# Setting up the distance tables of an attention kernel: far tests and tables divided over GpSimd and ScalarE, the branch flag computed behind the near distances, and two score maxima ahead of the branch

**Profile.** One profiled execution on the slowest core, in us unless ns is written; L12 is line 12 of the kernel. 1 busy time (PEld: TensorE's weight loads), 2 busy tenths in 40 slices (PEclk: granted clock), 3 DMA queues, 4 the chain that ended last, 5 costly groups with the idle time before them and its releaser, 6 DMA issues.

```text
span 625.0 us, 9581 instructions
## 1 busy us (share of the span) xinstructions
PE 611.5 (98%) x2998; PEld 500.2 (80%) x2998; DVE 442.0 (71%) x968; ACT 357.2 (57%) x788; POOL 465.4 (74%) x601
## 2 busy tenths in 40 slices
PE   7899999999999999999999999999999999999997
PEld 5567788888878888878888888888888888888885
DVE  6784776667877777642222299888888898888885
ACT  5653455556755556532222377667776666777664
POOL 6888798888778888776776676667666766676672
PEclk9899999999999999999999999999999999999999
DMA  9646447522121211012333300000010000100001
GB/s 219 182 123 186 111 126 209 151 63 73 39 72 39 68 34 35 4 46 93 101 102 101 102 1 2 0 1 1 1 69 0 2 0 1 68 2 0 2 0 68
DMA packets 63320, 38.97 MB, mean 62 GB/s; under 512 B 8480, under 2 KB 57632, under 8 KB 63264
## 3 DMA queue, kind: packets, MB, share of 16 engines
q1 hardware_dynamic: 61664, 37.51, 20.8%
q10 hardware_dynamic: 1600, 0.79, 0.5%
HBM read 34.08 MB, written 3.15 MB: 60 GB/s over the span
## 4 chain that ended last, share of the span: by engine, by line
PE 91%; DVE 4%; DMA 2%; issue 1%; ACT 1%; POOL 1%; SPq 0%; DVEq 0%
PE ps L697 41%; PE ps L727 39%; PE ps L627 3%; PE ps L611 2%; PE ps L640 1%; PE ps L594 1%; DMA arena<-in_k_dram 1%; PE ps L655 1%; PE ps L653 1%; PE ps L654 1%; DVE arena L1099 1%; DMA counts<-in_sizes_dram 1%; POOL arena L515 0%; DVE k_stack L1111 0%; DVE arena L1188 0%
## 5 line engine op out<-in xcount | busy, mean ns | idle before, releaser
L697 PE MATMUL ps<-xT_hi,wi_lo 128*128 128x512 f32 x384 | 152.4, 397 | 0.0
L697 PE MATMUL ps<-xT_lo,wi_hi 128*128 128x512 f32 x384 | 150.2, 391 | 0.0
L697 PE MATMUL ps<-xT_hi,wi_hi 128*128 128x512 f32 x384 | 149.9, 390 | 0.2 <-DVE g_lo L1167 0.2
L489 POOL TENSOR_TENSOR wi_lo<-w_raw,wi_hi 128x512 fp32r<-128x512 f32 x96 | 124.4, 1295 | 7.9
L501 POOL TENSOR_TENSOR wo_lo<-w_raw,wo_hi 128x512 fp32r<-128x512 f32 x94 | 122.3, 1301 | 7.8
L484 POOL TENSOR_SCALAR wi_hi<-w_raw 128x512 fp32r<-128x512 f32 x96 | 59.9, 624 | 47.9 <-PE ps L697 46.0
L499 POOL TENSOR_SCALAR wo_hi<-w_raw 128x512 fp32r<-128x512 f32 x94 | 59.8, 636 | 45.2 <-PE ps L727 45.2
L1167 DVE TENSOR_TENSOR g_lo<-ps,g_hi 128x512 fp32r<-128x512 f32 x93 | 63.9, 687 | 33.0 <-ACT g_hi L935 32.7
L935 ACT ACTIVATE g_hi<-ps 128x512 fp32r<-128x512 f32 x93 | 56.1, 604 | 53.5 <-DVE ps L1159 47.4
L697 PEld LDWEIGHTS ps<-xT_hi,wi_hi 128*128 128x128 f32 x384 | 72.2, 188 | 15.0 <-issue 0.9
L697 PEld LDWEIGHTS ps<-xT_lo,wi_hi 128*128 128x128 f32 x384 | 72.1, 188 | 14.3 <-issue 0.2
(11 more groups left out here) (95 smaller groups left out, 1152.6 us busy)
## 6 DMA issues: line engine op xcount, KB each, us to landing
w_raw<-in_moe_w_in_dram SPq DMA_DIRECT2D x32, 256.0 KB, 2.9
w_raw<-in_moe_w_out_dram SPq DMA_DIRECT2D x32, 256.0 KB, 3.1
arena<-in_k_dram SPq DMA_DIRECT2D x59, 64.0 KB, 2.3
arena<-in_q_dram SPq DMA_DIRECT2D x56, 64.0 KB, 2.4
arena<-in_v_dram SPq DMA_DIRECT2D x12, 256.0 KB, 3.9
out_dram<-arena SPq DMA_DIRECT2D x12, 256.0 KB, 2.2
arena<-in_v_dram SPq DMA_DIRECT2D x10, 192.0 KB, 3.4
arena<-in_k_dram SPq DMA_DIRECT2D x3, 448.0 KB, 5.1
```

What stands on the lines that cost most here:

```text
L489: pool.tensor_tensor(wi_lo[:, n % 2], w_raw[:, n % NF, 0:512], wi_hi[:, n % 2].bitcast(F32), ALU.subtract).then_inc(wi_lo_done, 1)
L697: mm = pe.matmul(dst, ws[:, n % 2, w], xs[:, kd, tok], start=i == 0, stop=i == 3 * KD - 1)
```

**Timings so far.**

| | before |
|---|---|
| time, median of 3 runs | 627.1 us (626.36 to 627.4) |
| time of the profiled execution | 627.1 us |
| its span in the profile | 625.0 us |
| TensorE busy in the span | 611.5 us (98%) |
| VectorE, ScalarE, GpSimd busy | 442.0, 357.2, 465.4 us |
| chain that ended last, by engine | TensorE 91%, VectorE 4%, DMA 2% |

**Computes.**

```python
scores = (q @ k.T) / sqrt(64)                 # 2 batches, 8 heads, 768 tokens, head size 64
rel = pos[:, None] - pos[None, :]
is_global = pos[None, :] < n_global           # 8, read at run time
is_local = (rel >= 0) & (rel < n_local)       # 96, read at run time
dist = where(is_global & ~is_local, n_local, abs(rel))
scores = where(is_global | is_local, scores - slope[head] * dist, -1e9)
a = exp(scores - max(scores)); a = a / (sum(a) + 1e-9)
x = a @ v                                     # to 1536 tokens x 512
h = x @ w_in;  g = maximum(0.01 * h, h);  x = g @ w_out           # 512 -> 2048 -> 512
h = x @ w_in2; g = P(h) / (Q(h) + 1e-6);  out = g @ w_out2        # cubic P, quadratic Q in |h|
```

**Change tried.** The four VectorE instructions on the near distances now come before the three that make the flag, and the first two pairs' maxima come before VectorE reads the flag. The two tests and the maximum for the 256 far columns go from VectorE to GpSimd (with one more GpSimd instruction that copies the integer grid to floats, and an addition in place of the maximum); VectorE keeps the last far instruction. Of the eight near tables GpSimd makes five and ScalarE three, ahead of the branch (before: all eight on GpSimd, behind the branch). Of the eight far tables ScalarE makes six, one pair's step earlier, and GpSimd the last two. Two loads are issued earlier: queries of tile 1 ahead of the values of tile 0, and the first weights ahead of the values of tile 1. TensorE does one filler product instead of three before its branch.

```diff
--- before.py
+++ after.py
@@ -40,7 +40,10 @@
     W = 2 * P
     COUNTS_DONE = 4
     NEAR_DONE = COUNTS_DONE + 4
-    DISTANCES_DONE = NEAR_DONE + 4
+    DISTANCES_DONE = NEAR_DONE + 1
+    NEAR_BY_POOL = (0, 2, 4, 6, 7)
+    NEAR_BY_ACT = (1, 3, 5)
+    FAR_BY_ACT = KD - 1
     LATE = 2 * STEPS - 4
     EARLY_WEIGHTS = 7
     assert H * D == DM and NGLOB + REACH == P and FIRST == NF
...
@@ -361,10 +367,10 @@
 
             load_queries(0, 0, first_qk_in)
             load_queries(0, 2)
+            load_queries(1)
             load_values(0)
-            load_queries(1)
+            load_weights_in(0, 0)
             load_values(1)
-            load_weights_in(0, 0)
             sp.dma_start(coef[:, 0:6], coefficients.partition_broadcast(P)).then_inc(coef_in, 16)
             load_weights_in(0, 1)
             sp.wait_ge(flag_done, 1)
@@ -386,7 +392,8 @@
                 load_values(TIL + 1)
                 load_weights(0, 5)
                 load_weights(0, 6)
-                sp.wait_ge(table_done, H)
+                sp.wait_ge(table_done, 2 * FAR_BY_ACT)
+                sp.wait_ge(last_tables_done, H - 2 * FAR_BY_ACT)
                 for j in range(AHEAD + 2, PAIRS):
                     i, hp = divmod(j, KD)
                     load_raw(j)
...
@@ -524,10 +535,19 @@
                 pool.tensor_tensor(xT_lo[:, hp, i * P:(i + 1) * P], early_x(j), hi.bitcast(F32), ALU.subtract
                                    ).then_inc(early_x_done, 1)
 
-            def make_first_tables(hp):
-                for h in (2 * hp, 2 * hp + 1):
-                    pool.tensor_scalar(tables[0][:, h], tmp[2][:, 0:P], -SLOPES[h] / SCALE, 1.0,
-                                       ALU.mult, ALU.mult).then_inc(first_table_done, 1)
+            far = slice(P, 3 * P)
+            beyond, others, steps = (x[:, far] for x in tmp[3:6])
+
+            def near_table(h):
+
+                pool.tensor_scalar(tables[0][:, h], tmp[2][:, 0:P], -SLOPES[h] / SCALE, 1.0,
+                                   ALU.mult, ALU.mult).then_inc(near_by_pool, 1)
+
+            def far_table(h):
+
+                pool.wait_ge(setup, DISTANCES_DONE)
+                pool.tensor_scalar(tables[1][:, h], tmp[2][:, far], -SLOPES[h] / SCALE, 1.0,
+                                   ALU.mult, ALU.mult).then_inc(last_tables_done, 1)
 
             def step(n, attend):
 
@@ -542,16 +562,28 @@
                     split_v(j)
                     scale_p(j)
 
+            pool.wait_ge(iota_done, 8)
+            pool.tensor_scalar(steps, rel[:, far], 1.0, 1.0, ALU.mult, ALU.mult).then_inc(far_tests, 1)
+            pool.wait_ge(setup, COUNTS_DONE)
+            pool.tensor_scalar(beyond, rel[:, far], count[:, 1:2], BIG, ALU.is_ge, ALU.mult).then_inc(far_tests, 1)
+            pool.tensor_scalar(others, key[:, far], count[:, 0:1], BIG, ALU.is_ge, ALU.mult).then_inc(far_tests, 1)
+            pool.wait_ge(setup, NEAR_DONE)
+            for h in NEAR_BY_POOL[:2]:
+                near_table(h)
+            pool.wait_ge(far_tests, 3)
+            pool.tensor_tensor(beyond, steps, beyond, ALU.add).then_inc(far_tests, 1)
+            for h in NEAR_BY_POOL[2:]:
+                near_table(h)
             pool.wait_ge(flag_done, 1)
             fast = pool.value_load(flag[0:1, 0:1], min_val=0, max_val=1)
             with pool.If(fast > 0):
-                pool.wait_ge(setup, NEAR_DONE)
-                for hp in range(KD):
-                    make_first_tables(hp)
                 for s in range(AHEAD):
                     if s >= 5:
                         split_early_x(s - 5)
                     scale_p(s)
+                    if s == 1:
+                        for h in range(2 * FAR_BY_ACT, H):
+                            far_table(h)
                     if s == 2:
                         high_w_in(0)
                     if s == 3:
@@ -760,7 +792,7 @@
             early_scores(0)
             early_scores(1)
             pe.wait_ge(flag_done, 1)
-            keep_busy(3)
+            keep_busy(1)
             fast = pe.value_load(flag[0:1, 0:1], min_val=0, max_val=1)
             with pe.If(fast > 0):
                 for s in range(2, AHEAD):
@@ -1003,13 +1035,17 @@
             load_keys(0, 0, first_qk_in)
             load_keys(0, 2)
             load_keys(1)
+            act.wait_ge(setup, NEAR_DONE)
+            for h in NEAR_BY_ACT:
+                act.activation(tables[0][:, h], tmp[2][:, 0:P], ACT.Copy, scale=-SLOPES[h] / SCALE
+                               ).then_inc(near_by_act, 1)
             act.wait_ge(flag_done, 1)
             fast = act.value_load(flag[0:1, 0:1], min_val=0, max_val=1)
             with act.If(fast > 0):
                 for s in range(AHEAD):
                     exps(s)
-                    if 1 < s < KD + 2:
-                        make_tables(s - 2)
+                    if 0 < s <= FAR_BY_ACT:
+                        make_tables(s - 1)
                     if s >= 4:
                         copy_early_x(s - 4)
                 for j in range(AHEAD - 4, AHEAD - 2):
@@ -1082,19 +1118,28 @@
                     return tables[1][:, head]
                 return swapped[0][:, head] if head < 6 else swapped[1][:, head - 6]
 
+            def near_table_ready(h):
+
+                if h in NEAR_BY_POOL:
+                    dve.wait_ge(near_by_pool, NEAR_BY_POOL.index(h) + 1)
+                else:
+                    dve.wait_ge(near_by_act, NEAR_BY_ACT.index(h) + 1)
+
             def negated_scores(j):
 
                 if j >= PRING:
                     dve.wait_ge(pT_ready, j - PRING + 1)
-                if j < KD:
-                    dve.wait_ge(first_table_done, 2 * j + 2)
-                elif j < 2 * KD:
+                if KD <= j < KD + FAR_BY_ACT:
                     dve.wait_ge(table_done, 2 * (j - KD) + 2)
+                elif j == KD + FAR_BY_ACT:
+                    dve.wait_ge(last_tables_done, H - 2 * FAR_BY_ACT)
                 elif own_half(j // KD) == 0 and halves(j) == (0, 1):
                     dve.wait_ge(swapped_in, 64)
                 for h in range(2):
                     c = 2 * (j % 4) + h
                     bank, c0 = s_slot(j, h)
+                    if j < KD:
+                        near_table_ready(2 * j + h)
                     dve.wait_ge(s_ready, 2 * j + h + 1 if j < AHEAD else 2 * j + 2)
                     dve.tensor_tensor_reduce(prob[:, j % PRING, h, half_cols(j)], ps[:, bank, c0:c0 + W][:, half_cols(j)],
                                              distances_of(j, h), -SCALE, 3.0e38, ALU.add, ALU.min,
@@ -1258,6 +1303,30 @@
             link(dve.scalar_tensor_tensor(count, count, 1.0, high, ALU.mult, ALU.add))
             link(dve.scalar_tensor_tensor(count, count, float(2 ** 32), low, ALU.mult, ALU.add))
 
+            def near_distances():
+
+                rel, key = (x.bitcast(I32)[:, 0:P] for x in tmp[0:2])
+                within, beyond, others = (x[:, 0:P] for x in tmp[2:5])
+                dve.tensor_scalar(beyond, rel, count[:, 1:2], BIG, ALU.is_ge, ALU.mult).then_inc(setup, 1)
+                dve.tensor_scalar(others, key, count[:, 0:1], BIG, ALU.is_ge, ALU.mult).then_inc(setup, 1)
+                chain[0] += 2
+                dve.wait_ge(setup, chain[0])
+                link(dve.tensor_tensor(beyond, rel, beyond, ALU.max))
+                dve.scalar_tensor_tensor(within, others, count[:, 1:2], beyond, ALU.max, ALU.min).then_inc(setup, 1)
+                chain[0] += 1
+
+            def far_distances():
+
+                within, beyond, others = (x[:, P:3 * P] for x in tmp[2:5])
+                dve.wait_ge(far_tests, 4)
+                dve.scalar_tensor_tensor(within, others, count[:, 1:2], beyond, ALU.max, ALU.min).then_inc(setup, 1)
+                chain[0] += 1
+
+            dve.wait_ge(iota_done, 8)
+            assert chain[0] == COUNTS_DONE
+            near_distances()
+            assert chain[0] == NEAR_DONE
+
             dve.tensor_scalar(flag_test[:, 0:1], count[:, 1:2], 1.0, None, ALU.is_ge).then_inc(flag_steps, 1)
             dve.wait_ge(flag_steps, 1)
             dve.scalar_tensor_tensor(flag_test[:, 1:2], count[:, 1:2], float(REACH), flag_test[:, 0:1],
@@ -1265,37 +1334,17 @@
             dve.wait_ge(flag_steps, 2)
             dve.scalar_tensor_tensor(flag[:], count[:, 0:1], float(NGLOB), flag_test[:, 1:2],
                                      ALU.is_le, ALU.mult).then_inc(flag_done, 1)
-
-            def distances_tests(c):
-
-                rel, key = tmp[0].bitcast(I32)[:, c], tmp[1].bitcast(I32)[:, c]
-                beyond, others = tmp[3][:, c], tmp[4][:, c]
-                dve.tensor_scalar(beyond, rel, count[:, 1:2], BIG, ALU.is_ge, ALU.mult).then_inc(setup, 1)
-                dve.tensor_scalar(others, key, count[:, 0:1], BIG, ALU.is_ge, ALU.mult).then_inc(setup, 1)
-                chain[0] += 2
-
-            def distances_within(c):
-
```

(28 more changed lines are left out.)

**Predicted.** The prediction took the start's chain to the first maximum, then ScalarE's pace and the fourth pair's loads as bounding the gain, with TensorE alone from about 46 us. It summed 0.4 + 0.6 = 1.0 us: 627.1 - 1.0 = 626.1 us, range 624.7 to 627.4.

**Outcome.** Change in run time: +0.40%.

| | before | after |
|---|---|---|
| median, same series | 626.48 us (624.13 to 629.31, 20 executions) | 629.31 us (625.81 to 632.63, 20 executions) |
| ratio after / before | | 1.0040, 95% interval 1.0023 to 1.0058 |
| profiled execution, its span | 627.1 us, 625.0 us | 630.74 us, 628.9 us |
| first product of the dense layers starts | 45.99 us | 49.58 us |
| from there to the end of the span | 579.0 us | 579.3 us |

The change made the kernel 0.4% slower; the 20 executions of before were taken beside those of after. Executions of one kernel lie some microseconds apart, so the ratios decide about times, and the traces show mechanisms. The ratio is an estimate of its own and not the quotient of the two medians. Of the 3.9 us that the span of the profiled execution grew, 3.59 us are there when the first product of the dense layers starts; behind it the two traces agree within 0.3 us.

The account below looks back on a forecast made before the run.

Parts of the forecast that it names:

- a term for the distances: At the start, near distances moved ahead of VectorE's flag tests: first maximum 0.7 us earlier, of which 0.4 us were counted.
- one for ScalarE: From 12 to 16 us, where ScalarE sets the pairs' pace: one far table pair leaves it, 0.71 us, counted as 0.6 us.
- The start shifts the end once.: From about 46 us the chain is TensorE alone, so a gain or loss at the start moves the end once, unmultiplied.
- The loads that the fourth pair releases: Loads released by the fourth pair's weighted values at 17.92 us start 1.0 us earlier; DMA is free, so the gain passes through.
- The first maximum starts 0.7 us earlier: At the start: distances end near 5.9 us, first tables near 6.25 us, first maximum near 6.5 us instead of 7.18 us.
- The flag's and branches' later place: Flag over 1 us later; ScalarE makes three tables, reads it and branches before its first exponential, leaving 0.4 us of gain.
- One far table pair less on ScalarE is worth 0.6 us.: From 12 to 16 us ScalarE is busy 4.00 of 4.00 us; 0.71 us leaves it, 0.6 us counted since others follow closely.
- The other side that was named: GpSimd's far tests and later branches delay first exponentials about 0.9 us more, ScalarE gain lost: about 628.0 us; slower given 0.11.

**Why the prediction was wrong.**

**What decided it.** The kernel became 0.4% slower (629.31 against 626.48 us, ratio 1.0040, 1.0023 to 1.0058) because TensorE ran at half its clock through the early pairs of heads. The change took out two of three filler products (matmuls that only keep TensorE busy) and moved the branch flag behind the near distances. TensorE reads that flag before its branch, and so it stood idle for 1.35 us between its first scores and the third pair's, against 0.48 us before. The scores of one pair then took 1.23 instead of 0.70 us from the fifth pair to the tenth, and the eleventh pair started 6.27 us later; after less waiting for one tile's keys and more for the next one's, 3.59 us were left when the dense layers began. It is shown from both sides. With two fillers taken from the kernel before and nothing else changed the ratio was 1.0048 (1.0029 to 1.0067), at 1.23 us a pair and a granted clock of 0.50 in the trace. With the change as it is, and only six more fillers around the wait for the flag, the pause shrank to 0.55 us, the fifth pair's scores took 0.70 us, and the ratio was 1.0000 (0.9987 to 1.0014). Three fillers behind that wait, as before, were not enough (1.0039, 1.0019 to 1.0059): with the late flag TensorE still paused for 1.24 and 0.55 us, and the trace reads 0.50 from 8 to 24 us.

**The step that failed.** The sum of the prediction has a term for the distances and one for ScalarE, and none for TensorE: the removed fillers, which the diff shows, and the later flag that TensorE waits for were put at nothing, without a reason. In their place the runs showed the low clock and its ratio of 1.004 to 1.005.

The Trainium skill, page "TensorE: Matmul & The Clock Gate", section "What's actually happening", says that the lower clock is TensorE's default and that activity releases it. The traces agree in part: six fillers more brought the fifth pair's scores from 1.23 to 0.70 us, but in after they stayed at 1.23 us although TensorE's records show it busy without a gap from 12 to 16 us.

**"The start shifts the end once."** Right. From the first product of the dense layers to the end the two traces need 579.0 and 579.3 us, so nearly all that the end lost, 3.59 of 3.9 us, was lost at the start. The loads that the fourth pair releases were to go out 1.0 us earlier and carry the gain on; they went out at 21.68 us instead of 17.94.

**"The first maximum starts 0.7 us earlier", of which 0.4 us were counted.** Wrong: it starts at 7.51 us against 7.18. The near distances did end sooner (6.09 against 6.35 us), but the sum left out what the tests of the 256 far columns cost on GpSimd, which makes the first table: 1.24 and 1.14 us, where VectorE needs 0.35 and 0.39 us. One of VectorE's two near tests took 0.50 us beside GpSimd's, and 0.28 us with the tests taken away from GpSimd. The flag's and branches' later place cost ScalarE nothing beyond that: its first exponential waited for the maximum. With the far tests back on VectorE the first maximum was at 6.44 us. Whether that reaches the end is open: with the far tests there and the fillers around the wait the ratio was 0.9982 (0.9959 to 1.0006).

**"One far table pair less on ScalarE is worth 0.6 us."** The relief came, and the end did not see it. With the fillers around the wait the eighth pair's scores came 0.58 us earlier than before (15.66 against 16.24 us), in spite of the later start. Then the next transposes waited for GpSimd, whose scaling stood behind 1.28 us of splitting the first weights, and the fourth pair ended at 18.01 us, against 17.92. The two tables that ScalarE gave up were part of that queue: GpSimd made them, in 0.90 us. With the splitting moved to the twelfth pair the loads that wait for the fourth pair did go out 0.62 us earlier, but then the chain of waits ran over GpSimd from 28.00 to 42.97 us, and a gain in time was not shown (0.9991, 0.9969 to 1.0014).

**The other side that was named**, first exponentials about 0.9 us later than counted and 628.0 us, had the direction, but neither the size nor the mechanism. It meant 0.9 us more than before, and the medians lie 2.83 us apart; the first exponential was late by only 0.33 us, and with that delay still in and the clock held nothing was lost.

**What to carry to other kernels.**

Filler matmuls are part of the schedule: before taking some out, or moving a semaphore that TensorE waits for, list TensorE's pauses up to its first dense stretch, and compare how long the same matmul takes before and after. When a start is rearranged, price each moved instruction on its new engine and ask which instruction behind it on that engine is the first to be missed. A gain on one engine is worth only what the next engine in the pair's chain lets through, above all when that engine took over the work.

**What the runs showed of the hardware.**

- Once low, the clock stayed low until 20 us (the kernel before with one filler) to 28 us (after, by the lengths of its products), although TensorE's records show it busy without a gap (4.00 of 4.00 us from 12 to 16 us in both): it ran score products, transposes and weighted values at 2.40 us a pair, where before, at the higher level, a pair took 1.4 to 2.2 us.
- The granted clock of a stretch can be wrong: in after it reads 1.00 from 12 to 16 us, in the kernel before with one filler 0.50, with equal lengths (1.23 us for the scores of a pair) and equal counts (20 matmuls) in both. The Trainium skill, page "TensorE: Matmul & The Clock Gate", section "Seeing it yourself", warns that the clock's trace events have been unreliable; this case agrees. Lengths of equal matmuls are the safer reading.
- In after, GpSimd's tests of 128x256 integers against a value per partition took 1.24 and 1.14 us, its plain copy of as many integers to floats 0.41 us; VectorE's same two tests in before took 0.35 and 0.39 us.
